# Gate and value projections of a fused attention and MoE kernel by a seven-product scheme, with weight sums prepared in the first stage

**Profile.** The page is one execution under the profiler, slowest core; times in us unless marked ns, Lnnn a source line. Parts: engine busy times, 40 slices in busy tenths (PEclk is TensorE's granted clock), DMA queues, the critical chain, the costliest instruction groups (busy, mean ns, idle before and its releaser), DMA issues.

```text
span 1769.9 us, 23443 instructions
## 1 busy us (share of the span) xinstructions
PE 1749.9 (99%) x9816; PEld 1433.6 (81%) x9816; DVE 705.8 (40%) x1116; ACT 462.1 (26%) x747; POOL 81.2 (5%) x34
## 2 busy tenths in 40 slices
PE   7999999999999999999999999999999999999999
PEld 6788888888888888888888888888888888888887
DVE  6666555656555555655721212121212212121211
ACT  4433332323232323333431212121212112121211
POOL 3310000000000000001330000000000000000000
PEclk9999999999999999999999999999999999999999
DMA  8002020202010100103320101010010101010000
GB/s 345 25 7 90 1 95 0 89 6 89 6 71 24 65 29 6 53 0 119 102 89 1 48 1 47 0 47 0 0 47 0 47 0 47 0 47 0 24 0 24
DMA packets 18750, 74.88 MB, mean 42 GB/s; under 512 B 2080, under 2 KB 2080, under 8 KB 15392
## 3 DMA queue, kind: packets, MB, share of 16 engines
q1 hardware_dynamic: 18144, 73.41, 11.6%
q10 hardware_dynamic: 576, 1.05, 0.2%
HBM read 55.57 MB, written 18.87 MB: 42 GB/s over the span
## 4 chain that ended last, share of the span: by engine, by line
PE 96%; DVE 3%; ACT 1%; DMA 0%; issue 0%; ACTq 0%
PE banks L580 92%; PE banks L562 1%; PE banks L543 1%; DVE act L471 1%; PE banks L550 1%; DVE act L473 0%; ACT act_hi L302 0%; ACT act L296 0%; DVE act_lo L475 0%; ACT weights L264 0%; DVE act L463 0%; DMA qk_in<-in_qk 0%; DVE rowsum_eps L436 0%; PE banks L602 0%; DVE probs L441 0%
## 5 line engine op out<-in xcount | busy, mean ns | idle before, releaser
L580 PE MATMUL banks<-x_hi,weights 128*128 128x512 f32 x2864 | 887.1, 391 | 1.2 <-DVE act L473 1.2
L580 PEld LDWEIGHTS banks<-x_hi,weights 128*128 128x128 f32 x2864 | 535.2, 188 | 113.3 <-DVE act L473 1.4
L580 PE MATMUL banks<-x_lo,weights 128*128 128x512 f32 x1432 | 557.8, 390 | 0.0
L580 PE MATMUL banks<-act_hi,weights 128*128 128x512 f32 x1152 | 362.0, 395 | 0.5 <-DVE act_lo L475 0.5
L580 PEld LDWEIGHTS banks<-x_lo,weights 128*128 128x128 f32 x1432 | 269.1, 188 | 56.3
L580 PE MATMUL banks<-weights,act_hi 128*128 128x512 f32 x864 | 266.0, 389 | 0.0
L580 PEld LDWEIGHTS banks<-act_hi,weights 128*128 128x128 f32 x1152 | 211.6, 188 | 44.7 <-DVE act_lo L475 0.9
L497 DVE TENSOR_TENSOR act<-act,banks 128x512 f32<-128x512 f32 x108 | 74.3, 688 | 417.4 <-PE banks L580 413.5
L580 PE MATMUL banks<-act_lo,weights 128*128 128x512 f32 x576 | 224.9, 391 | 0.0
L580 PEld LDWEIGHTS banks<-weights,act_hi 128*128 128x128 f32 x864 | 162.2, 188 | 33.8
L356 ACT ACTIVATE act_hi<-act 128x512 fp32r<-128x512 f32 x108 | 68.4, 633 | 457.2 <-PE banks L580 395.9
(11 more groups left out here) (44 smaller groups left out, 579.3 us busy)
## 6 DMA issues: line engine op xcount, KB each, us to landing
qk_in<-in_qk SPq DMA_DIRECT2D x36, 512.0 KB, 5.8
y_scratch<-stage SPq DMA_DIRECT2D x9, 1024.0 KB, 5.0
stage<-y_scratch SPq DMA_DIRECT2D x9, 1024.0 KB, 6.5
raw<-in_w SPq DMA_DIRECT2D x12, 768.0 KB, 4.3
raw<-in_w SPq DMA_DIRECT2D x16, 512.0 KB, 12.4
v_rows<-in_v SPq DMA_DIRECT2D x32, 256.0 KB, 5.8
out<-v_rows SPq DMA_DIRECT2D x8, 1024.0 KB, 4.7
v_rows<-in_v ACTq DMA_DIRECT2D x4, 256.0 KB, 6.7
```

The costliest lines, as they stand in the source:

```text
L580: last = nc.tensor.matmul(dst, stationary, moving, start=start and j == 0, stop=stop and j == 2)
```

**Starting point.**

| what | value |
|---|---|
| time, median of 3 runs | 1772.51 us (1772.29 to 1773.1) |
| profiled execution | 1772.53 us, its span 1769.9 us, mean granted clock 0.999 |
| TensorE matmul busy | 1749.9 us (99%), 9816 instructions |
| TensorE weight loads busy (beside the matmuls) | 1433.6 us (81%) |
| VectorE, ScalarE, GpSimd busy | 705.8 us (40%), 462.1 us (26%), 81.2 us (5%) |
| chain of waits that ended last | 96% TensorE, 3% VectorE, 1% ScalarE |
| DMA | 74.88 MB, mean 42 GB/s |
| issue to landing, store of y, 1024 KB | 5.0 us |
| issue to landing, load of q and k of a group, 512 KB | 5.8 us |
| issue to landing, store of the output, 256 KB | 2.7 us |

**Task.**

```python
def reference(q, k, v, w_in, w_out, w_gate, w_val, w_out2):   # names shortened
    # chunked attention: 8 x 8 heads, 576 tokens in chunks of 64, head size 64
    attn = softmax(q_c @ k_c^T / 8) ; x = attn @ v_c           # x: 4608 tokens x 512
    h = x @ w_in                                               # 512 x 2048
    g = np.where(h > 0, h, np.exp(np.minimum(h, 0)) - 1)
    y = g @ w_out                                              # 2048 x 512
    gate = 1 / (1 + np.exp(-(y @ w_gate)))                     # 512 x 1536
    val = y @ w_val                                            # 512 x 1536
    return (gate * val) @ w_out2                               # 1536 x 512
```

**Change tried.** The gate and the value projection of the second stage, each a product of a weight matrix with y, are cut into 2 x 2 quarters: two halves of the depth (256 each), two blocks of 128 features, two halves of a span of 768 tokens. Each is then made of seven products of quarter size instead of eight, in the form with 4 sums of weight quarters and 4 sums of y quarters, and 7 further additions of products (BEGINS marks the products that are not summed onto the bank's former content). The matmuls of these products have 384 moving columns instead of 512, two depth steps and three parts each. There are 6 spans with 6 pairs of feature blocks. Each product ends in one of two PSUM banks, from which ScalarE and VectorE read it; a third of an output matmul group (z_part, 512 columns, three matmuls) stands between two products. The seven operands of y, hi and lo, are made once for each span by GpSimd and ScalarE. The seven weight operands, hi and lo, are made in the first stage by GpSimd from pieces which SyncE loads, and are stored to scratch memory (`prepare`, one pair of feature blocks in each of the tiles 1 to 6, five pieces one after the other, in SyncE's queue between the loads of tile + 1 for groups 0 and 1 and those for groups 2 and 3). In the second stage they are streamed from there, 1.8 MB for each half of a pair, through a ring of three buffers, 72 times in all. The last weights stay on chip.

```diff
-    FB1, FB2 = w1.shape[0], w2.shape[0]
...
+    FP = w_gv.shape[0]
+    SPAN_GROUPS = 6
+    SPAN = SPAN_GROUPS * P
+    SPANS = TILES * TOK // SPAN
+    HS = SPAN // 2
+    KH = KT // 2
+    NOPS = 7
+    HALVES = 2 * FP * SPANS
+    RING = 3
+    A_SLOTS = 6
...
+        x_lo = at_room("x_lo", [P, KT, TOK], 34816, F32R)
+        qk_in = at_room("qk_in", [P, GROUPS, 2, HEADS, CHUNK], 36864)
+        v_rows = at_room("v_rows", [P, GROUPS, DM], 40960)
+        stage = at_room("stage", [P, KT, TOK], 43008)
...
+        prep_raw = at_room("prep_raw", [P, 8 * P], 49664)
+        prep_parts = at_room("prep_parts", [P, 2 * 8 * P], 50688, F32R)
...
+        x_op = at_room("x_op", [P, NOPS, 2, KH, HS], 0, F32R)
+        gates = at_room("gates", [P, 4, HS], 10752)
+        ring = at_room("ring", [P, RING, KH, 2, NOPS, P], 12288, F32R)
...
+        wo = at_room("wo", [P, FP, 2, 2, DM], 24576, F32R)
+        y_in = at_room("y_in", [P, KT, SPAN], 36864)
+        t_sum = at_room("t_sum", [P, 4, KH, HS], 39936)
+        z_rows = at_room("z_rows", [P, SPAN_GROUPS, DM], 43008)
+        a_ring = at_room("a_ring", [P, A_SLOTS, 2, HS], 46080, F32R)
         rowmax = sb("rowmax", [P, PAIRS, 2])
...
+        W_OP = (0, 4, 1, 5, 3, 2, 6)
+        BEGINS = (True, True, False, False, True, False, False)
+        ACT_READ = {0: 1, 2: 2, 7: 3}
+        DVE_READ = {1: 1, 3: 2, 4: 3, 5: 4, 6: 5, 8: 6, 9: 7, 10: 8, 11: 9, 12: 10, 13: 11}
+        OUTPUTS = ((0, 0), (1, 1), (1, 0), (0, 1))
+        def op_source(j):
+            def y_part(half_k, half_t):
+                return y_in[:, KH * half_k:KH * (half_k + 1), HS * half_t:HS * (half_t + 1)]
+            return (y_part(0, 0), t_sum[:, 1, :, :], y_part(1, 0), t_sum[:, 2, :, :], t_sum[:, 0, :, :], t_sum[:, 3, :, :],
+                    y_part(1, 1))[j]
...
+            def prepare(pair):
+                for k in range(5):
+                    if k < 4:
+                        sp.dma_start(prep_raw[:, 0:4 * P], w_gv[pair, k // 2, k % 2, :, :]).then_inc(prep_loaded, 16)
+                    else:
+                        sp.dma_start(prep_raw[:, :], w_out2[pair, :, :]).then_inc(prep_loaded, 16)
+                    sp.wait_ge(prep_done, 5 * pair + k + 1)
+                    if k < 4:
+                        n = 2 * NOPS * P
+                        sp.dma_start(gv_scratch[2 * pair + k // 2, :, (k % 2) * n:(k % 2 + 1) * n],
+                                     prep_parts[:, 0:n].bitcast(F32)).then_inc(prep_stored, 16)
+                    else:
+                        sp.dma_start(wo_scratch[pair, :, :], prep_parts[:, :].bitcast(F32)).then_inc(prep_stored, 16)
+            def load_ring(half):
+                sp.dma_start(ring[:, half % RING, :, :, :, :].rearrange("p k w o c -> p (k w o c)").bitcast(F32),
+                             gv_scratch[half % (2 * FP), :, :]).then_inc(ring_loaded[half % RING], 16)
...
-            with sp.Fori(1, TILES - 1) as tile:
+            with sp.Fori(1, FP + 1) as tile:
+                load_qkv(tile + 1, EARLY)
+                store_y(tile - 1)
+                prepare(tile - 1)
+                load_qkv(tile + 1, LATE)
...
+            sp.wait_ge(scores_done, GROUPS * TILES)
+            sp.wait_ge(attn_done, GROUPS * TILES)
+            sp.wait_ge(y_stored, 16 * -(-SPAN // TOK))
             load_y(0)
-            late = [b for b in range(FB2) if UNDER[b] == FB1 - 1]
-            for b in range(late[0] if late else FB2):
-                load_w2(b)
+            sp.wait_ge(prep_stored, 16 * 5 * FP)
+            last_tile = FB1 * (TILES - 1)
+            for half, block_freed in enumerate((7, 9, 11)):
+                sp.wait_ge(y_done, last_tile + block_freed + 1)
+                load_ring(half)
+            for p, block_freed in ((0, 12), (1, 13), (2, 14)):
+                sp.wait_ge(y_done, last_tile + block_freed + 1)
...
+            for span in range(SPANS):
+                if span + 1 < SPANS:
+                    sp.wait_ge(op_lo_ready, NOPS * (span + 1))
+                    load_y(span + 1)
+                for h in range(2 * FP):
+                    half = 2 * FP * span + h
+                    if half + RING < HALVES:
+                        sp.wait_ge(product_done, NOPS * (half + 1))
+                        load_ring(half + RING)
...
+            def sums(piece):
+                a21, a11, a12, a22, s1, s2, s3, s4 = (prep_raw[:, i * P:(i + 1) * P] for i in range(8))
+                nc.gpsimd.tensor_tensor(s1, a21, a22, ALU.add).then_inc(prep_summed, 1)
+                nc.gpsimd.tensor_tensor(s3, a11, a21, ALU.subtract).then_inc(prep_summed, 1)
+                pool.wait_ge(prep_summed, 4 * piece + 1)
+                nc.gpsimd.tensor_tensor(s2, s1, a11, ALU.subtract).then_inc(prep_summed, 1)
+                pool.wait_ge(prep_summed, 4 * piece + 3)
+                nc.gpsimd.tensor_tensor(s4, a12, s2, ALU.subtract).then_inc(prep_summed, 1)
+                pool.wait_ge(prep_summed, 4 * piece + 4)
+            for p in range(FP):
+                for k in range(5):
+                    n = 5 * p + k
+                    pool.wait_ge(prep_loaded, 16 * (n + 1))
+                    if k < 4:
+                        sums(4 * p + k)
+                        src = prep_raw[:, P:8 * P]
+                        parts = prep_parts[:, 0:2 * NOPS * P].rearrange("p (w c) -> p w c", w=2)
+                        hi, lo = parts[:, 0, :], parts[:, 1, :]
+                    else:
+                        src = prep_raw[:, :].rearrange("p (b m) -> p b m", b=2)
+                        parts = prep_parts[:, :].rearrange("p (b w m) -> p b w m", b=2, w=2)
+                        hi, lo = parts[:, :, 0, :], parts[:, :, 1, :]
+                    wait(pool, prep_stored, 16 * n)
+                    nc.gpsimd.tensor_copy(hi, src).then_inc(prep_hi, 1)
+                    pool.wait_ge(prep_hi, n + 1)
+                    nc.gpsimd.tensor_tensor(lo, src, hi.bitcast(F32), ALU.subtract).then_inc(prep_done, 1)
+            for span in range(SPANS):
+                b11, b12 = y_in[:, 0:KH, 0:HS], y_in[:, 0:KH, HS:]
+                b21, b22 = y_in[:, KH:, 0:HS], y_in[:, KH:, HS:]
+                t1, t2, t3, t4 = (t_sum[:, i, :, :] for i in range(4))
+                pool.wait_ge(y_loaded, 16 * (span + 1))
+                nc.gpsimd.tensor_tensor(t1, b12, b11, ALU.subtract).then_inc(t_ready, 1)
+                nc.gpsimd.tensor_tensor(t3, b22, b12, ALU.subtract).then_inc(t_ready, 1)
+                pool.wait_ge(t_ready, 4 * span + 1)
+                nc.gpsimd.tensor_tensor(t2, b22, t1, ALU.subtract).then_inc(t_ready, 1)
+                pool.wait_ge(t_ready, 4 * span + 3)
+                nc.gpsimd.tensor_tensor(t4, b21, t2, ALU.subtract).then_inc(t_ready, 1)
+                for j in range(NOPS):
+                    pool.wait_ge(op_hi_ready, NOPS * span + j + 1)
+                    nc.gpsimd.tensor_tensor(x_op[:, j, 1, :, :], op_source(j), x_op[:, j, 0, :, :].bitcast(F32),
+                                            ALU.subtract).then_inc(op_lo_ready, 1)
...
+            def copy_first_product(n, m):
+                act.wait_ge(product_done, 2 * NOPS * n + m + 1)
+                nc.scalar.activation(first_product[:, :], product(m), ACT.Copy).then_inc(act_read, 1)
+            def gate(n, i):
+                act.wait_ge(dve_read, 11 * n + 2 + i)
+                nc.scalar.activation(gates[:, i, :], gates[:, i, :], ACT.Sigmoid).then_inc(sig_done, 1)
+            def round_a(n, p, i):
+                if i == 0:
+                    act.wait_ge(dve_read, 11 * n + DVE_READ[9])
                 else:
-                    W2_LATE.setdefault(min(2 * FB2 - 1, max(2, freed[b] - 2 * FB1)), []).append(b)
-            def gate(tile, f):
-                n = FB2 * tile + f
...
+            def moe2_span(span, first=False, last=False):
+                for p in range(FP):
+                    n = FP * span + p
+                    new_ops = p == FP - 1 and not last
+                    copy_first_product(n, 0)
+                    if not (first and p == 0):
+                        round_a(n - 1, (p - 1) % FP, 3)
+                        act.wait_ge(a_lo_ready, 4 * n - 3)
+                    act.wait_ge(product_done, 2 * NOPS * n + 3)
+                    nc.scalar.activation(gates[:, 0, :], product(2), ACT.Sigmoid).then_inc(act_read, 1)
+                    for i in range(1, 4):
+                        gate(n, i)
...
+                    for m in range(7, 14):
+                        if new_ops:
+                            act.wait_ge(product_done, 2 * NOPS * n + m + 1)
+                            round_op(span + 1, m - 7)
+                        if m == 9:
+                            round_a(n, p, 0)
+                        if m == 11:
+                            round_a(n, p, 1)
+                            if p == 0 and not first:
+                                evacuate_z(span - 1)
+                        if m == 12:
```

(203 more changed lines are left out.)

218 lines of the change are left out of this document (90 added, 128 removed).

**Estimate beforehand.** TensorE was taken to bound the kernel, its matmuls busy for 99% of the span. 1772.5 us less 56 us of matmul savings plus 144 us of idle time gave 1860 us, range 1780 to 1905.

**Outcome.** New time over old: 1.0715, so slower.

The change makes the kernel slower: 1898.7 us (median of 4 runs, 1898.0 to 1900.9) against 1772.4 us. The ratio is 1.0715, with a 95% interval from 1.0701 to 1.0730. The profiled execution has a span of 1899.1 us at a mean granted clock of 0.954, where before had 1769.9 us at 0.999.

A forecast was written before the change was run, and what follows sets the result against it.

The forecast's parts named there:

- the load of q and k of group 2: First stage, SyncE's queue: held behind the whole preparation, 50 to 55 us against a 34 us gap; TensorE idles 144 us.
- a weight piece: First stage preparation: load, subtraction, four sums and copy with handshakes, about 11 us a piece, five pieces a tile.
- The copy: GpSimd's copy in the preparation of a weight piece, an estimated 1.3 us.
- the four sums: GpSimd's four sums of 128 columns for a weight piece in the preparation, about 1.8 us.
- the prediction's own line for a subtraction: Fit to GpSimd's subtractions in the kernel before: 225 ns plus 2.13 ns a column.
- the subtraction: GpSimd's subtraction for a weight piece of 896 columns in the preparation, 2.1 us.
- the load at 5 us: SyncE's load of a weight piece, queued behind a store of 0.9 MB, about 5 us by the page's landing times.
- the gain of the second stage: Second stage projections: 14.8 us instead of 16.3 us a pair of feature blocks; 36 pairs save about 56 us.
- The cost of a 384-column matmul: Second stage, TensorE: about 176 ns, between 227 ns for 512 columns and 125 ns for 256.
- The waiting term: First stage: TensorE idle about 24 us in each of six tiles, waiting for q and k, 144 us in all.
- The other way that the prediction named: First stage: overlapping loads and quick sums and copies hide the preparation under 34 us a tile, about 1718 us; faster 0.17.

**Why the prediction was right.**

**The main cause: the preparation stands ahead of the loads of q and k.** The prediction said that SyncE's queue would hold back the load of q and k of group 2 behind the whole preparation of the weights, that this would take 50 to 55 us where 34 us were free with the load's 6 us still to come, and that TensorE would idle 24 us in each of six tiles, 144 us in all. The trace of the change has a preparation of 50.8 us in the queue (254.7 to 305.5 us), gaps of up to 24.1 us, and 143.4 us of waiting for q and k. With the loads put ahead of the preparation, and nothing else changed, the kernel took 1741.8 us in place of 1898.7 us; with only group 3's left behind it, 1802.2 us; and with the preparation alone put into the kernel before, at the same place, that kernel took 1923.1 us in place of 1771.8 us.

**The terms of a piece.** About 11 us for a weight piece were forecast, and 10.1 to 10.6 us were measured (265.4 to 276.0 us, store to store, is the longest). The copy, an estimate without a row of its own, was put at 1.3 us and took 0.93 us; the four sums were put at 1.8 us and took 2.0 us (0.46 to 0.62 us each), which is also what the prediction's own line for a subtraction, 225 ns and 2.13 ns a column, gives for four of 128 columns; the subtraction at 2.1 us and took 2.2 us; the load at 5 us and took 4.3 us to land, with the issue and the wait beside it. When each load was put ahead of the store before it, it landed in 3.0 us, and the kernel took 1871.2 us: the load did wait for the store ahead of it, 1.3 us of the landing time.

**What the sum left out: the clock behind a gap.** The first stage grew by 157.1 us, not by 144 us. The sum had idle time only and put nothing for what follows it. The other 14 us are TensorE at half its clock behind each of six gaps: for some 5 us, at a granted clock of 0.50, three matmuls start every 1.28 us in place of 0.68 us, a loss of 2.3 us a gap. The Trainium skill (TensorE: Matmul & The Clock Gate, section "Wait — 56ns, not 53.3ns?") says that matmuls that follow each other closely start N / 1.2 GHz apart while the array is cold, which would be 427 ns for 512 columns; the trace agrees, with 1.28 us for three.

**What was mis-sized: the gain of the second stage.** 56 us were forecast from 84 matmuls of 176 ns in place of 72 of 227 ns for a pair of feature blocks, and 27.9 us came (888.1 to 860.2 us), so the second stage took 28 us more than the 832 us forecast for it. The cost of a 384-column matmul, read between those of 512 and of 256 columns, was right: eighteen in a row take 3.15 us, 175 ns each. Two things were missing beside it.

- At the turn of each of five spans GpSimd subtracts seven operands while VectorE is at its densest. VectorE's instructions with both operands in the on-chip memory then took up to 2.2 us in place of 0.56 us, it read a product late, and TensorE stood still for 1.8 us, behind some of the gaps with slow clock. With three of the subtractions put off in each span behind the first, the kernel with the loads first fell from 1741.8 to 1726.2 us, 15.7 us, and its second stage takes 843.5 us in place of 858.4 us. With GpSimd's subtractions cut to 16 of 384 columns it fell to 1726.2 us as well, while with ScalarE's roundings cut in the same way the five gaps stayed, at 1.2 us. The prediction had no term for this: it priced the second stage by its matmuls alone. The Trainium skill (GPSIMD Engine Reference, section 8, Key points) says that GpSimd shares its SBUF interfaces with VectorE and contends with VectorE's instructions that have two SBUF inputs; the trace agrees, down to the instructions with one input in PSUM, which kept 0.55 us.
- The steady part has a pair in 23.24 us (14 x 1.76 us less two output thirds of 0.70 us) where the prediction's prices give 22.95 us, 10 us over 36 pairs. This is nearly all that is left of the 28 us. With the output matmuls put together in nines the kernel fell from 1726.2 to 1720.6 us, so about half of that goes away with two thirds of the changes between the two kinds of matmul. The stream of weights has no part in it: with a seventh of each buffer loaded the kernel took 1725.7 us.

**The total.** 1772.5 - 56 + 144 = 1860 us was forecast; 1772.5 + 157 - 28 gives 1901.5 us from the profiled execution, which took 1900.9 us itself, and the median is 1898.7 us. The waiting term was right within 1 us. The other two both erred to the fast side and added up, so the loss came out as 126 us where 88 us were forecast. The time lies only 6 us inside the upper end of the range, 1905 us: the mechanism and the direction were read from the trace, but that the range held was in part luck. The other way that the prediction named, a preparation that hides, was put at 1718 us (its own terms give 1716.5 us). With the preparation hidden and nothing else changed the kernel took 1741.8 us, because the gain of the second stage was overrated there too. Only with three of GpSimd's subtractions put off and the output matmuls put together as well did it come to 1720.6 us.

**What to carry to other kernels.**

- A queue that issues transfers in program order and waits in between is an engine like the others: before work with a round trip in it (load, compute, store) is put into it, read from the trace how long the next load behind it may wait. Here 51 us stood where about 28 us were free, and moving one line was worth 157 us, more than the whole scheme.
- A saving counted in matmul columns has to be read against what the other engines do at the turns. Look there for instructions that take longer than the same ones elsewhere, not only for engines with a high share of busy time.
- A gap in TensorE's work costs more than its length: here 2.3 us on top of a gap of 24 us, 1.4 us on top of one of 8.6 us (with only the loads of group 3 behind the preparation), and up to 1.6 us, in the next twelve matmuls alone, on top of one of 1.8 us.

**What the runs showed of the hardware.**

- GpSimd and VectorE collide by kind of operand. Beside a GpSimd subtraction of 768 columns (1.85 to 2.2 us), a VectorE instruction of 384 columns with both inputs in the on-chip memory took up to 2.2 us, mostly 1.3 us and more, in place of 0.56 us; one with an input in PSUM took 0.55 us, beside GpSimd or not. The slowed ones end about 0.4 us behind the end of the subtraction that they ran beside (with three subtractions put off: 1012.07 us behind 1011.66 us, and 1014.19 us behind 1013.77 us), so they look like instructions that waited for it to end, and not like slower ones.
- A gap of 1.9 us may or may not bring TensorE's clock down. In the kernel with the loads first, behind the gap before 1161.3 us the granted clock was 0.72 over the next 6 us, and behind the one before 1020.0 us it stayed at 1.00. Behind the gaps of 1.2 us it stayed up in all five cases.
- Matmuls of 384 columns cost 175 ns in a row, and each change between them and those of 512 columns about 12 ns more (5.23 us in place of 5.28 us with four changes fewer).
- A DMA stream of 176 GB/s into the on-chip memory, beside TensorE at work, had no effect on the matmuls' period (1.76 us with it and with a stream of 44 GB/s).
